# Token routing and two expert stages on one core: search products one step later, comparison in four pieces, settling reordered, fifth blocks of 480 tokens

## The diff under test

In the blocks, `pieces` is 2 as before: VectorE still compares in two halves at two steps, but TensorE makes all 20 count products at the second step instead of ten at each. In phase 0 the comparison of the four usual rounds is cut into four pieces of 40 columns, and five products follow each. After phase 0's search, the list of members is made from `taken` and `first_s` directly; `settle_tokens` goes behind `finish(0)`, and `mark_ordered` behind the scan of the members. On ScalarE `place_part` of the next group stands ahead of the casts and of `keep_w2` of this one, for the last four groups. In the fifth block of each expert the hidden layer is computed for 480 columns on TensorE, ScalarE and VectorE instead of 512; the `down` products keep all four tiles of 128 rows.

```diff
+LAST = CAP - (BPE - 1) * CH
+def pieces(k, r):
+    return 4 if k == 0 and r < TRIED else 2
+
+def above_made(k, r, p):
+    n = k * ROUNDS + r
+    return 2 * n + 2 * min(n, TRIED) + p + 1
+
+def tokens(i):
+    return slice(0, LAST) if i % BPE == BPE - 1 else slice(0, CH)
...
-            def count_half(k, r, half):
-                n = k * ROUNDS + r
-                pe.wait_ge(above_ready, 2 * n + half + 1)
-                for q in range(half * groups // 2, (half + 1) * groups // 2):
+            def count_piece(k, r, p):
+                per = groups // pieces(k, r)
+                pe.wait_ge(above_ready, above_made(k, r, p))
+                for q in range(p * per, (p + 1) * per):
                     mm = pe.matmul(cP, columns(q), above[:, :, q * Q:(q + 1) * Q], start=(q == 0), stop=(q == groups - 1))
-                if half == 1:
+                if p == pieces(k, r) - 1:
                     mm.then_inc(counted, 1)
...
-                    mm = pe.matmul(hP[f % 2][:], c.w1_s[b][s][:, d, f * P:(f + 1) * P], x[:, d, :],
+                    mm = pe.matmul(hP[f % 2][:, tokens(i)], c.w1_s[b][s][:, d, f * P:(f + 1) * P], x[:, d, tokens(i)],
...
                         r, part = divmod(n - FIRST_ROUND, 3)
-                        if part < 2:
-                            count_half(k, r, part)
-                        else:
+                        if part == 1:
+                            count_piece(k, r, 0)
+                            count_piece(k, r, 1)
+                        elif part == 2:
                             all_counts(k, r)
...
             for r in range(TRIED):
-                count_half(0, r, 0)
-                count_half(0, r, 1)
+                for p in range(pieces(0, r)):
+                    count_piece(0, r, p)
                 all_counts(0, r)
...
-                act.activation(hh[f % 2][:], hP[f % 2][:], ACT.Relu).then_inc(hh_ready, 1)
+                act.activation(hh[f % 2][:, tokens(i)], hP[f % 2][:, tokens(i)], ACT.Relu).then_inc(hh_ready, 1)
...
-            for g in range(GROUPS):
+            for g in range(GROUPS - 4):
                 place_part(0, g)
-                if g >= GROUPS - 4:
-                    split_high(0, 2 * (g - GROUPS + 4))
-                    split_high(0, 2 * (g - GROUPS + 4) + 1)
-                    keep_w2(0, g - GROUPS + 4)
+            for g in range(GROUPS - 4, GROUPS):
+                if g == GROUPS - 4:
+                    place_part(0, g)
+                if g + 1 < GROUPS:
+                    place_part(0, g + 1)
+                split_high(0, 2 * (g - GROUPS + 4))
+                split_high(0, 2 * (g - GROUPS + 4) + 1)
+                keep_w2(0, g - GROUPS + 4)
...
             exact_if_over(0)
-            settle()
-            pick(0)
-            members(0)
+            close_filled()
+            pick_code(0)
+            ph.do(dve.scalar_tensor_tensor(out=member[:], in0=first_s[:], scalar=code[:], in1=taken[:],
+                                           op0=ALU.is_equal, op1=ALU.mult))
+            dve.tensor_tensor_scan(upto_m[:], member[:], member[:], 0.0, ALU.add, ALU.max).then_inc(own_ready, 1)
+            mark_ordered()
             slots(0)
             for g in range(GROUPS):
                 hits(0, g)
             finish(0)
+            settle_tokens()
```

More of the change, by code:

```diff
@@ L815, in exact_if_over @@
                     for r in range(TRIED, ROUNDS):
-                        count_half(k, r, 0)
-                        count_half(k, r, 1)
+                        count_piece(k, r, 0)
+                        count_piece(k, r, 1)
                         all_counts(k, r)
@@ L1114, in lower_hi, with above_piece @@
                                                op0=ALU.add, op1=ALU.min))
[L1116 to L1119, removed]
+            def above_piece(k, r, p):
+                w = NG // pieces(k, r)
+                here = slice(p * w, (p + 1) * w)
+                dve.tensor_tensor(above[:, :, here], bid[:, here].unsqueeze(1).to_broadcast([P, T, w]),
+                                  thr[:].unsqueeze(2).to_broadcast([P, T, w]), ALU.is_ge).then_inc(above_ready, 1)
             def spread_counts(k, r):
@@ L1195, in exact_if_over @@
                     for r in range(TRIED, ROUNDS):
-                        above_half(k, r, 0)
-                        above_half(k, r, 1)
+                        above_piece(k, r, 0)
+                        above_piece(k, r, 1)
                         spread_counts(k, r)
@@ L1214, in exact_if_over, with settle_tokens @@
                 dve.wait_ge(phase_dv, ph.base + ph.n)
-            def settle():
+            def settle_tokens():
                 ph.do(dve.tensor_tensor(gain[:], taken[:], first_s[:], ALU.mult))
@@ L1220, in settle, with close_filled @@
                                                op0=ALU.mult, op1=ALU.add))
+            def close_filled():
                 ph.do(dve.tensor_tensor(left[:], left[:], cnt8[:], ALU.subtract))
                 ph.do(dve.tensor_scalar(closed[:], left[:], 0.5, None, ALU.is_le))
+            def settle():
+                settle_tokens()
+                close_filled()
             def settle_last():
@@ L1228, in settle_last, with pick_code @@
                 ph.do(dve.memset(closed[:], 1.0))
-            def pick(k):
+            def pick_code(k):
                 ph.do(dve.tensor_tensor(cand[:], closed[:], ordered[:], ALU.subtract))
@@ L1235, in pick, with mark_ordered @@
                 dve.tensor_scalar(order_i[:, k:k + 1], code[:], -1.0, float(E), ALU.mult, ALU.add).then_inc(order_known, 1)
+            def mark_ordered():
                 ph.do(dve.tensor_scalar(cand[:], c.emin[:], code[:], None, ALU.is_equal))
                 ph.do(dve.tensor_tensor(ordered[:], ordered[:], cand[:], ALU.add))
+            def pick(k):
+                pick_code(k)
+                mark_ordered()
             def members(k):
@@ L1293, in low @@
                 dve.wait_ge(hh_ready, FC * i + f + 1)
-                dve.scalar_tensor_tensor(out=hl[f % 2][:], in0=hP[f % 2][:], scalar=0.0,
-                                         in1=hh[f % 2][:].bitcast(F32), op0=ALU.max,
+                dve.scalar_tensor_tensor(out=hl[f % 2][:, tokens(i)], in0=hP[f % 2][:, tokens(i)], scalar=0.0,
+                                         in1=hh[f % 2][:, tokens(i)].bitcast(F32), op0=ALU.max,
                                          op1=ALU.subtract).then_inc(hl_ready, 1)
@@ L1358, in beside @@
                         if part < 2 and r < TRIED:
-                            above_half(k, r, part)
+                            above_piece(k, r, part)
                         elif part == 2:
@@ L1421, in _ @@
             for r in range(TRIED):
-                above_half(0, r, 0)
-                above_half(0, r, 1)
+                for p in range(pieces(0, r)):
+                    above_piece(0, r, p)
                 if r == 0:
```

## The computation

```python
def _moe_ref(x, w_gate, w1, w2):
    N, D = x.shape
    cap = N // E                                # 2528
    flat = (x @ w_gate).flatten()
    for idx in np.argsort(-flat):
        tok, e = (int(idx) // E, int(idx) % E)
        if assigned[tok] >= 0 or counts[e] >= cap:
            continue
        assigned[tok] = e
        counts[e] += 1
    for e in range(E):
        mask = assigned == e
        out[mask] = np.maximum(x[mask] @ w1[e], 0.0) @ w2[e]

def _moe2_ref(x, w_gate, w1, w2):
    logits = x @ w_gate
    expert_idx = np.argmax(logits, axis=1)
    ...
    out[mask] = gate_w[mask, None] * (np.maximum(xe @ w1[e], 0.0) @ w2[e])
```

## Where the time went without the edit

| what | value |
|---|---|
| time, median of 3 runs | 2460.96 us (2459.98 to 2465.94) |
| time of the profiled execution | 2455.32 us |
| its span | 2453.5 us |
| TensorE busy over the span | 2280.8 us (93%) |
| VectorE busy / ScalarE busy | 1382.1 us (56%) / 815.3 us (33%) |
| 229 to 291 us (phase 0 and what follows up to the blocks): granted clock | 0.50 |
| 291 to 425 us (blocks of the first expert): TensorE busy of 134.00, clock | 129.96 us, 0.98 |
| 1097 to 1365 us (last two experts): TensorE busy of 268.00 | 265.88 us |
| phase 0, one search round, from one comparison's start to the next's | 7.53 us (229.07 to 236.60) |
| phase 0, `gain`, `home`, `dead` of the settling, on VectorE | 0.24, 0.24, 0.33 us |
| phase 0, products of groups 0 to 4 of the member list | every 1.95 us (256.23, 258.18, 260.14, ...) |
| first product of the first block | about 290 us |

### Profiler output for the unedited kernel

One profiled execution on the slowest core, in us unless ns is written; L12 is line 12 of the kernel. 1 busy time (PEld: TensorE's weight loads), 2 busy tenths in 40 slices (PEclk: granted clock), 3 DMA queues, 4 the chain that ended last, 5 costly groups with the idle time before them and its releaser, 6 DMA issues. The chain is left out here.

```text
span 2453.5 us, 51857 instructions
## 1 busy us (share of the span) xinstructions
PE 2280.8 (93%) x18040; PEld 2116.5 (86%) x18041; DVE 1382.1 (56%) x3367; ACT 815.3 (33%) x2027; POOL 917.8 (37%) x1036
## 2 busy tenths in 40 slices
PE   7884599999999999999999949999999999999997
PEld 7773578888888888888898849999999999999997
DVE  7887777776777767667744434343343333333332
ACT  4441224233242423324333213333333333333332
POOL 4441122333242323323423344445353535335333
PEclk9996599999999999999999979999999999999999
DMA  8991102121111212112211122122121211211111
GB/s 300 334 330 51 52 27 70 38 73 39 62 46 39 68 37 70 40 33 74 79 54 60 44 69 77 39 78 78 48 75 45 77 43 41 82 47 42 40 43 39
DMA packets 86191, 182.94 MB, mean 75 GB/s; under 512 B 14319, under 2 KB 50930, under 8 KB 86067
## 3 DMA queue, kind: packets, MB, share of 16 engines
q0 software_dynamic: 31872, 85.58, 11.2%
q1 hardware_dynamic: 33330, 75.00, 8.9%
q10 hardware_dynamic: 20864, 20.71, 2.7%
HBM read 118.94 MB, written 64.13 MB: 75 GB/s over the span
## 5 line engine op out<-in xcount | busy, mean ns | idle before, releaser
L1758 DVE SCALAR_TENSOR_TENSOR m_hl<-m_hP,m_hh 128x256 fp32r<-128x256 f32 x664 | 275.1, 424 | 526.2 <-ACT m_hh L1717 448.8
L1717 ACT ACTIVATE m_hh<-m_hP 128x256 fp32r<-128x256 f32 x664 | 247.6, 384 | 510.6 <-PE m_hP L1668 505.5
L1012 ACT ACTIVATE m_hh<-m_hP 128x512 fp32r<-128x512 f32 x320 | 191.7, 599 | 648.0 <-PE m_hP L884 604.6
L753 POOL DMA_INDIRECT y_rows<-m_rows,m_dest x164 | 181.0, 1104 | 569.7 <-DVE m_dest L1334 521.0
L1294 DVE SCALAR_TENSOR_TENSOR m_hl<-m_hP,m_hh 128x512 fp32r<-128x512 f32 x320 | 220.7, 690 | 296.1 <-ACT m_hh L1012 280.5
L1606 POOL DMA_INDIRECT m_xg<-y_rows,m_idx x170 | 167.9, 988 | 100.9 <-POOL m_idx L1602 71.2
L743 POOL DMA_INDIRECT m_xg<-h_rows,m_idx x164 | 184.4, 1124 | 56.1 <-issue 37.5
L1617 POOL DMA_INDIRECT out_dram<-m_rows,m_dest x166 | 168.0, 1012 | 50.6 <-issue 50.6
L1602 POOL COPY m_idx<-rows_i 128x2 int32 (+1 forms) x85 | 15.6, 184 | 404.7 <-ACT m_meta L1721 374.7
L1679 PE MATMUL m_yP<-w_1h,m_hh 128*128 128x256 f32 x672 | 138.7, 288 | 0.6 <-DVE m_hl L1758 0.6
L1679 PE MATMUL m_yP<-w_0h,m_hh 128*128 128x256 f32 x656 | 135.9, 288 | 0.0
(11 more groups left out here) (293 smaller groups left out, 5677.1 us busy)
## 6 DMA issues: line engine op xcount, KB each, us to landing
w_raw<-in_moe_w_dram SPq DMA_DIRECT2D x32, 1024.0 KB, 7.2
f_in<-in_f_logit_dram SPq DMA_DIRECT2D x39, 512.0 KB, 5.3
x_in<-in_x_dram SPq DMA_DIRECT2D x39, 512.0 KB, 6.5
h_rows<-rows ACTq DMA_DIRECT2D x39, 512.0 KB, 6.4
m_xg<-y_rows,m_idx POOLq DMA_INDIRECT x170
out_dram<-m_rows,m_dest POOLq DMA_INDIRECT x166
m_xg<-h_rows,m_idx POOLq DMA_INDIRECT x164
y_rows<-m_rows,m_dest POOLq DMA_INDIRECT x164
```

The lines of the kernel that those rows point to most:

```text
L753: pool.indirect_dma_start(dst[:, :], bass.IndirectOffsetOnAxis(ap=dest[:, k:k + 1].bitcast(U32), axis=0), rows[(i - 1) % 2][:, k, 0:ROW].b ...
L1012: act.activation(hh[f % 2][:], hP[f % 2][:], ACT.Relu).then_inc(hh_ready, 1)
L1717: act.activation(hh[f % AHEAD][:], hP[f % AHEAD], ACT.Relu).then_inc(hh_ready, 1)
L1758: dve.scalar_tensor_tensor(out=hl[f % AHEAD][:], in0=hP[f % AHEAD], scalar=0.0, in1=hh[f % AHEAD][:].bitcast(F32), op0=ALU.max, op1=ALU.su ...
```

## Expected

TensorE was taken to bound the blocks, busy 130 of 134 us, with phase 0 wholly on the path. Savings of 10 + 5 + 5.5 + 5, about 25 us, gave 2436 us, between 2427 and 2448 in 8 of 10 cases.

## On the chip

The edit saved 1.4% of the run time.

The changed kernel takes 2428.3 us (median of 4 runs, 2427.26 to 2428.96), the kernel before 2461.05 us on the same chip. The ratio is 0.9862 (95% interval 0.985 to 0.9874): 1.4% or 32.7 us faster.

What follows compares the result with a forecast made beforehand.

Steps and rivals of the forecast that it cites:

- Waits for the comparison: In the blocks, the first count put off a step: 10 of 15.4 us of TensorE waiting go, the rest returns before `down`.
- Joining the two groups of ten products: In the blocks' search rounds: one pair of switches on TensorE saved, 0.2 us in each of 24 rounds, 5 us.
- Columns: In 8 fifth blocks of 48 products: 32 columns fewer save 0.0145 us a product on TensorE, 5.5 us.
- Phase 0: Ahead of the blocks, wholly on the path: shorter comparison idling, direct members and earlier placing together give 5 us.
- The four pieces: Phase 0 search: VectorE's idle falls from 1.37 to about 0.7 us, less 0.15 for extra starts; 2 us over four rounds.
- The placing ahead of the casts: Last groups of phase 0's member list: spacing falls from 3.05 to 2.3 us, saving 2.5 us.
- Making the members directly: After phase 0's search: about 1.3 us leaves the chain, of which 0.9 comes back behind the list.
- the settling behind the list: Behind phase 0's member list: 0.9 of the 1.3 us taken out of the chain comes back.

## Review

### Why the prediction came out as it did

The time, 2428.3 us, lies inside the predicted 2427 to 2448 us, near its fast end, and all four terms had the right sign. The main term, however, came out nearly twice as large as predicted, and two smaller ones were too large by 3.2 us together, which hid part of that.

The main cause of the gain is that TensorE makes the first ten count products later, in the six searches that run beside the experts' blocks. In the kernel before, TensorE stopped in two of the four rounds of such a search for 0.9 to 1.5 us, until VectorE had made the first half of the comparison, although expert products that did not need it stood right behind. With the first ten count products moved behind these alone, the kernel took 2436.5 us instead of 2456.8, and the blocks were 19.2 us shorter, of 31.3 us that the whole change saves in its two stages. With all twenty at the later step, joined, and nothing else changed, it took 2435.2 us, and the blocks were 22.3 us shorter.

- Waits for the comparison. The prediction let 10 of 15.4 us go, because VectorE, with its work unchanged, would be late all the same and make TensorE wait at the next low half (the low part of the hidden values, which VectorE makes and `down` needs). This is the step that failed: the part that was to come back did not, and the term measured 19.2 us instead of 10. VectorE does reach the comparison as late as before (1.6 us after the start of `down` in both), but it is not late at the next low half. After TensorE's pause VectorE had sat idle for 3.04 us there, waiting through ScalarE for the hidden part that TensorE had not made meanwhile, and it still sits idle for 0.65 us with the pause gone. Of the 15.4 us, only 0.4 us came back as listed waits for the low half, and 0.8 us in the kernel with the whole change. The term is larger than the listed waits because a stop costs a little more than its listed wait (a stop of 1.46 us cost 1.53), and because in the fourth round of each search, with the groups apart, the first ten count products stand in a gap of 0.3 us that the list does not hold: one stretch with 1.65 us of listed waits became 2.2 us shorter.
- Joining the two groups of ten products: predicted 5 us, measured 3.1 us (blocks of 1109.7 us joined, 1112.8 apart). In a full stream joining gives 0.3 us, more than the 0.2 predicted: the third round of a search takes 11.52 us apart and 11.21 us joined. But in the second and the fourth it gives nothing, since in the fourth, for one, the time saved is spent idle in front of the next low half. The term was multiplied by all 24 rounds and should have been by 12.
- Columns: predicted 5.5 us, measured 4.2 with this part alone. The mechanism held, and a product of 480 columns costs 11 to 12 ns less than one of 512, where 14.5 had been taken in proportion to the columns. The Trainium skill, page "TensorE: Matmul & The Clock Gate", section "Back-to-back issue gap", gives N/2.4 + 2.5 ns for N columns as the gap of an isolated product at the high clock; by it 32 columns are worth 13.3 ns, an estimate, and the trace comes near that with 11 to 12. The same section gives 216 ns by this formula and about 131 ns for a stream of weight loads and products, both for 512 columns; the stream of this kernel has 230 ns (0.46 us for two), and here the measurement decides.
- Phase 0 (the search ahead of the blocks and the member list behind it): predicted 5 us, measured 4.8 by the trace (86.83 to 82.02 us). That the sum fits is luck, as two errors cancel. The four pieces give 0.39 us in each of three rounds and cost 0.14 us in the first, where VectorE has a reduction of 1.46 us to do while TensorE counts: 1.0 us in all instead of 2. The placing ahead of the casts brings the products of the eighth and last group of the member list 3.3 us nearer to the first's (16.98 us behind them before, 13.70 after) instead of 2.5, since the last groups now follow each other on TensorE every 1.96 us, VectorE's pace. Making the members directly gives 1.3 us, and the settling behind the list takes back 0.9, as predicted. The Trainium skill, page "Perfetto Trace Analysis", section "Optimizing Scalar/DVE Operations", says that where VectorE is not saturated but causes bubbles on other engines, breaking up its instructions may let work end sooner; three of the four rounds bear it out with 0.39 us each, and the first does not.
- The sum: 25 us predicted, 31.3 us in the stages that were changed. The medians lie 32.7 us apart. The scan and the second layer, unchanged, differ by up to 4.7 and 5.8 us between profiles of different kernels, and the 1.4 us left are within that; where they come from is not shown.

### What to carry to other kernels

When the bounding engine waits for a side task in an in-order stream, look whether independent work stands right behind the wait: moving the consumer behind that work can give back the whole wait, here 19.2 us for 15.4 us of listed waits. Before counting on a wait to come back elsewhere, read the helper engine's idle time after the pause: here it was 3.04 us against a pause of 1.46, so the two waited in turns, and the helper had room for its next hand-over. A saving per occurrence must be multiplied only by the occurrences where the stream is full: in a stretch that ends in another wait it was worth nothing here.

### What the runs showed of the hardware

A short group of other products set into the stream of expert products costs more than its own products: ten count products (bf16) at 1.23/2 = 0.62 us by the joined group took 0.68 us, the `down` row ahead of them took 0.58 instead of 0.48 us and the `up` row behind 0.57 instead of 0.46 us. That is about 0.3 us a group, and joining two groups saved it once. The type of the count products alone is not what does it: around the sum of the counts, which is f32, the rows ahead and behind are lengthened alike (0.58 and 0.57 us), here in the kernel before:

```profile
322.97 0.65 PE L894 MATMUL m_yP<-w_0h,m_hl 128*128 128x264 f32 x4
323.55 0.48 PE L788 MATMUL m_bank<-m_spread,ones 64*128 64x128 f32 x2
323.96 0.73 PE L884 MATMUL m_hP<-m_xh,w_0h 128*128 128x512 f32 x2
324.53 0.63 PE L884 MATMUL m_hP<-m_xh,w_0l 128*128 128x512 f32 x2
```

What does it was not tried.

The second layer, with the same code in all kernels, took 1002.3 us in two profiles, 1004.3 to 1004.8 in three, and 1008.0 in that of the whole change, at a granted clock of 1.00 in most of it; in the last one most blocks took 11.73 to 11.80 us, where most took 11.71 or 11.72 in the kernel before. What sets it was not tried and stays open.
